# Four-unit routing groups up to unit 20, with the choice of a group spread over three attention steps

## The chip, the cores and the metric

One NeuronCore of a Trainium2 chip runs the whole program. The metric is the device time of one execution in microseconds. Each time is that of a run on the chip; one execution was also recorded by the hardware profiler.

## The reference

Three computations follow each other. First a linear attention with decay, for 4 batches, 8 heads, 768 positions and 48 channels a head:

```
for t in range(S):
    state = alpha[:, :, t, :, None] * state + einsum('bhd,bhe->bhde', k[:, :, t], v[:, :, t])
    y[:, :, t] = einsum('bhd,bhde->bhe', q[:, :, t], state)
```

Then a mixture of experts that takes one expert of 8 for each of the 3072 tokens x of 384 numbers, and last a gated network:

```
logits = x @ w_gate;  e_idx = argmax(logits)
out[mask] = gate_w[mask] * eom[mask, e] * (relu(x[mask] @ w1[e]) @ w2[e])    # mask: e_idx == e
h = (x @ w1) * (x @ w2) @ w3;  result = h @ w_out
```

## The kernel before, in words

The kernel is written for the five engines by hand: each engine has its own instruction list, and semaphores order them. Three stages follow each other.

Attention runs over 24 units of 128 tokens (U = 24; a unit is one chunk of one batch). In step i of its loop VectorE first prepares unit i+1 (`prepare`: a scan `behind` L867, khat L874, a scan `before` L878, qhat L883), then updates the state of unit i (`update`, L889), and then does routing work, if any is due. TensorE's step i computes the scores (L420) and turns khat (L425) of unit i, turns the output of unit i-2 into rows and multiplies it with the gate weights (L465), then attends unit i-1 (L434), adds to the state (L452) and adds the carried state (L442). ScalarE evacuates these results. GpSimd masks the scores in place (L357, two instructions a step), subtracts a third of a weight piece (L319) in steps 5 to 22 to split it into a high and a low part, starts a rounding DMA (L304) every third step, and queues the indirect DMAs (`scatter`, L348) that write the rows of a unit into `sorted_x`, ordered by expert. The DMA queue of SyncE loads alpha, then q and k, then v of each unit, in that order (`load_unit`); each load waits until the buffers of earlier units are free.

Routing is done for groups of units, listed in GROUPS. `choose(n)` on VectorE joins the parts of the logits (L910), finds the largest (L913), compares (L914), marks by a descending number (L915), reduces to ktop (L916), makes the one-hot row hot (L917) and adds the counts in upto (L919), one instruction for each unit of the group. `rank_group(n)` on TensorE (L475, L476) multiplies hot and upto with triangular and full matrices of ones, which gives each token its rank in its expert. `assign(n)` on VectorE (L930 to L933) turns rank and expert into a slot. For a group that ends before unit b, `choose` comes in step b+1, `rank_group` and `assign` in step b+2, and TensorE waits for the slots in step b+3, where the scatters begin too, at most two in a step; those that would come after step 23 are queued behind the loop. The last group, and the assignment of the one before it, are done behind the loop in any case. Each small instruction of `choose` and `assign` waits for the one before it (`turn`). The parts of the logits lie in a ring of 8 units, and ScalarE waits for `joined` before it overwrites one.

Behind the loop TensorE multiplies w3 and w_out in advance (into last_two, L512), while VectorE makes the tables of the experts. SyncE waits until all 24 scatters have landed, clears the end of expert 0, and loads the first sorted tile (L242). From there TensorE runs the 31 expert tiles and the six groups of the last network, nearly all in L512.

Of the kernel before, what the change touches and what calls it, by code (L numbers as in the profile page):

```python
# [5 lines left out]
P = 128  # L6
# [5 lines left out]
ALU = mybir.AluOpType  # L12
# [6 lines left out]
def wait(eng, sem, count):  # L19

    if not isinstance(count, int) or count > 0:
        eng.wait_ge(sem, count)


def build(nc, qk, alpha, v, gate_cols, stream, w3_t, out, E, F, D):
# [22 lines left out]
    sorted_y = nc.dram_tensor("sorted_y", [NT * P, DM], F32, kind="Internal").ap()  # L48
    WO = 2
    FIRST = WO + 4  # L50
    GROUPS = [(0, 4), (4, 8), (8, 12), (12, 14), (14, 16), (16, 18), (18, 20), (20, 22), (22, 24)]
    group_of = [n for n, (a, b) in enumerate(GROUPS) for _ in range(a, b)]
    RING = 8
    PIECES = stream.shape[0]
    SEG = P + 1
    RUN = NP * SEG
# [3 lines left out]
    with ExitStack() as ctx:  # L60
# [12 lines left out]
        def region(limit, *specs):  # L73

            offset, made = base[0], []
            for name, shape, dt in specs:
# [41 lines left out]
            nc.alloc_sbuf_tensor_at(n, s, F32, offset=o) for n, s, o in _packed(base[0] - 4 * 4 * WCOLS + 4 * U * DM, [  # L118
                ("logit", [P, U, 2 * E]), ("parts", [P, RING, NP, 2 * E]), ("top", [P, U]), ("shifted", [P, U, E]), ("key", [P, U, E]),
                ("rev", [P, E]), ("ktop", [P, U]), ("hot", [P, U, E]), ("cmp_", [P, NT, E]),  # L120
# [83 lines left out]
        def _(sp):  # L204
            def load_stage(n):

                wait(sp, stage_used, n - STAGES + 1)
                sp.dma_start(stage[:, n % STAGES, :], stream[n]).then_inc(stage_in[n % STAGES], 16)
# [24 lines left out]
            def clear_end_of(e, landed):  # L233

                row = nc.sync.value_load(free_row[0:1, e:e + 1], min_val=0, max_val=(E + 1) * REG - P)
                sp.dma_start(sorted_x[bass.ds(row, P), :], zero_row[:]).then_inc(landed, 16)
# [6 lines left out]
            for e in range(1, E):  # L243
                clear_end_of(e, other_pads)
            for n in range(FIRST, PIECES):
                load_stage(n)
# [17 lines left out]
        def _(pool):  # L264
# [105 lines left out]

            scatter_step = []
            for u in range(U):
                ready = GROUPS[group_of[u]][1] + 3
                while scatter_step.count(ready) == 2 and ready < U:
                    ready += 1
                scatter_step.append(min(ready, U))
# [20 lines left out]

            pool.wait_ge(slots_made, len(GROUPS) + 1)
            pool.wait_ge(y_out, 16 * NT)
            for c in range(CH):  # L400
                for b in range(B):
                    wait(pool, d_tr, c)
                    i = c * B + b
# [6 lines left out]
        def _(pe):  # L410
            t = nc.tensor

            def scores(i):
                pe.wait_ge(k_scaled, i + 1)
                pe.wait_ge(q_scaled, i + 1)
                wait(pe, att_in, 2 * i)
                for p in range(NP):
                    for r in range(2):
                        half = slice(r * HALF, (r + 1) * HALF)
                        last = t.matmul(ps_s[r][:, p * P:(p + 1) * P], lhsT=khat[half, i % 2, p * P:(p + 1) * P],  # L420
                                        rhs=qhat[half, i % 3, p * P:(p + 1) * P], start=True, stop=True)
                last.then_inc(scored, 1)
                wait(pe, k_nat_in, i)
                for p in range(NP):
                    last = t.transpose(ps_n[:, p * P:(p + 1) * P], khat[:, i % 2, p * P:(p + 1) * P], ident[:])  # L425
                last.then_inc(k_nat, 1)
# [30 lines left out]
            def turn_channels(i):  # L457
                pe.wait_ge(x_t_in, i + 1)
                wait(pe, x_kept, i)
                wait(pe, logits_in, i)  # L460
                if i == 0:
                    pe.wait_ge(gates_in, 16)
                    pe.wait_ge(picked, 2)
                for p in range(NP):
                    last = t.matmul(ps_xn[:, p * SIDE:(p + 1) * SIDE], lhsT=x_t[:, p, :], rhs=turn_gates[:, p, :],  # L465
                                    start=True, stop=True)
                last.then_inc(x_turned, 1)

            def rank_group(n):

                a, b = GROUPS[n]
                pe.wait_ge(counted, n + 1)
                wait(pe, slots_made, n)
                dst = ps_rank[:, 0:(b - a) * E]
                t.matmul(dst, lhsT=later[:], rhs=hot[:, a:b, :].rearrange("p u e -> p (u e)"), start=True, stop=False)  # L475
                last = t.matmul(dst, lhsT=ones[:], rhs=upto[:, a:b, :].rearrange("p u e -> p (u e)"), start=False,  # L476
                                stop=True)
                if b == U:
                    last = t.matmul(ps_total, lhsT=ones[:], rhs=upto[:, U, :], start=True, stop=True)
                last.then_inc(ranked, 1)  # L480

            pe.wait_ge(consts, 5)
            for i in range(U):
                scores(i)
                if i > 1:
                    turn_channels(i - 2)
                wait(pe, updated, i)
                for n, (a, b) in enumerate(GROUPS):
                    if i == b + 3:
                        pe.wait_ge(slots_made, n + 1)  # L490
                for n, (a, b) in enumerate(GROUPS):
                    if i == b + 2:
                        rank_group(n)
                if i > 0:
                    attend(i - 1)
                add_to_state(i)
                if i > 0:
                    add_carried(i - 1)
# [157 lines left out]
            w3_part(7, rear).then_inc(wp_made, 1)  # L656
            pe.wait_ge(weights, PIECES)
            group(0, True)
# [5 lines left out]
        def _(act):  # L664
# [29 lines left out]
            def keep(i):  # L694
                act.wait_ge(x_turned, i + 1)
                both = ps_xn.rearrange("p (n c) -> p n c", n=NP)
                s.copy(x_all[:, i, :].rearrange("p (n c) -> p n c", n=NP), both[:, :, 0:PAIR]).then_inc(x_kept, 1)
                wait(act, joined, group_of[i - RING] + 1 if i >= RING else 0)
                s.copy(parts[:, i % RING, :, :], both[:, :, PAIR:SIDE]).then_inc(logits_in, 1)

# [148 lines left out]
        def _(dve):  # L849
            d = nc.vector  # L850
# [43 lines left out]
            def turn(ins):  # L894

                turns[0] += 1
                ins.then_inc(route, 1)
                dve.wait_ge(route, turns[0])

            def choose(n):  # L900

                a, b = GROUPS[n]
                w = b - a
                lg = logit[:, a:b, 0:E]
                rev_w = rev[:].unsqueeze(1).to_broadcast([P, w, E])

                def each(ap):
                    return ap[:, a:b].unsqueeze(2).to_broadcast([P, w, E])
                dve.wait_ge(logits_in, b)
                d.tensor_reduce(logit[:, a:b, :], parts[:, a % RING:a % RING + w, :, :].rearrange("p u n g -> p u g n"), AX_X,  # L910
                                ALU.add).then_inc(joined, 1)
                dve.wait_ge(joined, n + 1)
                turn(d.tensor_reduce(top[:, a:b], lg, AX_X, ALU.max))  # L913
                turn(d.tensor_tensor(key[:, a:b, :], lg, each(top), ALU.is_ge))  # L914
                turn(d.tensor_tensor(key[:, a:b, :], key[:, a:b, :], rev_w, ALU.mult))  # L915
                turn(d.tensor_reduce(ktop[:, a:b], key[:, a:b, :], AX_X, ALU.max))  # L916
                turn(d.tensor_tensor(hot[:, a:b, :], rev_w, each(ktop), ALU.is_equal))  # L917
                for u in range(a, b):
                    total_of = d.tensor_tensor(upto[:, u + 1, :], upto[:, u, :], hot[:, u, :], ALU.add)  # L919
                    if u < b - 1:  # L920
                        turn(total_of)
                total_of.then_inc(counted, 1)
                dve.wait_ge(counted, n + 1)
# [16 lines left out]
            for i in range(U):  # L940
                if i + 1 < U:
                    prepare(i + 1)
                update(i)
                for n, (a, b) in enumerate(GROUPS):
                    if i == b + 2:
                        assign(n)
                    if i == b + 1:
                        choose(n)

            def h_rest(banks, n, high, low, i):  # L950

# [19 lines left out]

            w3_low_part(0)
            assign(len(GROUPS) - 2)
            choose(len(GROUPS) - 1)
            assign(len(GROUPS) - 1)

            d.scalar_tensor_tensor(free_row[:], rev[:], float(REG), ps_total, ALU.mult, ALU.add).then_inc(route, 1)
# [137 lines left out]
def _packed(start, specs, end):  # L1115

    for name, shape in specs:
        size = 4
        for n in shape[1:]:
            size *= n  # L1120
        yield name, shape, start
        start += size + 31 & ~31
    assert start <= end, (start, end)
# [55 lines left out]
```

## Time and profile before

| | |
|---|---|
| median of 3 runs | 809.33 us (805.73 to 813.04) |
| profiled execution | 809.83 us, its span 808.0 us |
| instructions | 14901 |
| TensorE (PE) busy | 769.8 us, 95% |
| VectorE (DVE) busy | 331.1 us, 41% |
| ScalarE (ACT) busy | 252.6 us, 31% |
| GpSimd (POOL) busy | 247.5 us, 31% |
| mean granted clock of TensorE | 0.987 |

The busy shares are means over the whole span. Attention ends some 158 us after the start, and the expert tiles and the last network fill the rest; what concerns the change lies in the first 171 us. A time is counted from the start of the span. PEld is TensorE's loading of weights, which overlaps its matmuls. Idle time of an engine stands in brackets, with what ended it.

### The profile page before, as it was taken

To read this page: it belongs to the slowest core of one execution; us is meant where nothing else is said; L and a number is where in the kernel's file an instruction comes from. 1 tells how busy PE (TensorE), PEld (TensorE's weight loads), DVE (VectorE), ACT (ScalarE), POOL (GpSimd) and SP (SyncE) were. 2 spreads that over 40 slices of the span, in tenths; PEclk is the share of its full clock that TensorE was granted. 3 is DMA by queue.
4 is the path that set the end of the run, shared out by engine and by line. 5 is a ranking of instruction groups with operands and counts; after the bars stand their busy time and mean duration, and the time that the engine had idled before them with its cause. 6 is when DMAs were issued, how large, how long until landed. Compare 5 with 4: busy or idle time off the path is not lost.

```text
span 808.0 us, 14901 instructions
## 1 busy us (share of the span) xinstructions
PE 769.8 (95%) x5065; PEld 676.9 (84%) x5066; DVE 331.1 (41%) x595; ACT 252.6 (31%) x551; POOL 247.5 (31%) x199
## 2 busy tenths in 40 slices
PE   5978888987999999999999999999999999999998
PEld 4877777876999999999999999888888888888886
DVE  7899999664222222222222224332313323133131
ACT  4655564613222222222223222231212312123120
POOL 3365585514325357535265403200101002000000
PEclk9999999998999999999999999999999999999999
DMA  6877887368738478757487412110100101000001
GB/s 237 314 255 261 281 291 236 111 215 297 237 118 272 141 279 288 241 191 242 158 268 225 140 46 61 44 38 26 41 30 19 42 26 39 30 9 13 26 1 40
DMA packets 43894, 117.67 MB, mean 146 GB/s; under 512 B 5200, under 2 KB 14160, under 8 KB 43856
## 3 DMA queue, kind: packets, MB, share of 16 engines
q1 hardware_dynamic: 19680, 57.97, 21.8%
q0 software_dynamic: 13664, 39.33, 14.2%
q10 hardware_dynamic: 10512, 19.86, 7.1%
q8 instruction: 24, 0.39, 0.2%
q14 instruction: 14, 0.11, 0.0%
HBM read 70.15 MB, written 17.10 MB: 108 GB/s over the span
## 4 chain that ended last, share of the span: by engine, by line
PE 82%; DVE 6%; issue 4%; DMA 4%; ACT 1%; SPq 1%; POOL 0%; ACTq 0%; DVEq 0%; POOLq 0%
PE bank L512 58%; PE last_two L512 11%; PE bank L569 3%; PE bank L420 2%; PE bank L465 2%; DVE behind L867 1%; PE bank L434 1%; PE bank L442 1%; PE bank L543 1%; DVE before L878 1%; DMA al_t<-in_alpha 1%; DMA xn<-sorted_x 1%; PE bank L617 1%; DMA qk_t<-in_qk 1%; PE bank L425 1%
## 5 line engine op out<-in xcount | busy, mean ns | idle before, releaser
L512 PE MATMUL bank<-xdt,wt 128*128 128x512 f32 x648 | 151.5, 390 | 0.0
L512 PEld LDWEIGHTS bank<-xdt,wt 128*128 128x128 f32 x648 | 121.2, 188 | 25.1
L512 PE MATMUL bank<-wt,xt_r 128*128 (+1 forms) x558 | 137.9, 401 | 1.1 <-DVE xt_r L1019 1.1
L512 PE MATMUL bank<-wt,ht_r 128*128 x744 | 136.8, 338 | 0.0
L512 PEld LDWEIGHTS bank<-wt,ht_r 128*128 128x128 f32 x744 | 128.0, 188 | 0.1
L332 POOL TENSOR_TENSOR wt<-stage,wt 128x1536 fp32r<-128x1536 f32 x32 | 112.1, 3504 | 48.7 <-DMA wt<-stage 48.4
L512 PEld LDWEIGHTS bank<-wt,xt_r 128*128 128x128 f32 x558 | 104.5, 192 | 22.2 <-issue 1.3
L954 DVE TENSOR_TENSOR ht_r<-bank,ht_r 128x512 fp32r<-128x512 f32 x62 | 39.9, 686 | 127.4 <-ACT ht_r L722 127.4
L404 POOL DMA_INDIRECT xd<-sorted_y,slot x24 | 24.7, 1030 | 198.2 <-issue 97.4
L512 PE MATMUL bank<-c_r,wp 128*128 128x512 f32 x288 | 66.9, 391 | 0.0
L833 ACT CAST c_r<-c_sb 128x512 fp32r<-128x512 f32 x48 | 29.8, 621 | 111.6 <-DVE c_sb L1094 111.6
L512 PEld LDWEIGHTS bank<-c_r,wp 128*128 128x128 f32 x288 | 54.1, 188 | 11.8
L304 POOL DMA_DIRECT2D wt<-stage x36 | 24.4, 680 | 105.6 <-PE bank L512 73.8
L1019 DVE TENSOR_TENSOR xt_r<-bank,xt_r 128x384 fp32r<-128x384 f32 x31 | 17.3, 557 | 91.4 <-ACT xt_r L763 91.4
L357 POOL TENSOR_SCALAR_AFFINE_SELECT att<-att 128x512 f32<-128x512 f32 x48 | 34.6, 745 | 61.5 <-ACT att L671 61.5
L512 PE MATMUL last_two<-xdt,wt 128*128 128x512 f32 x216 | 52.9, 389 | 0.0
L420 PE MATMUL bank<-qhat,khat 64*128 64x128 f32 x384 | 29.8, 296 | 23.9 <-issue 15.8
L1094 DVE TENSOR_TENSOR c_sb<-bank,a_sb 128x512 f32<-128x512 f32 x24 | 16.6, 692 | 82.5 <-PE bank L512 81.0
L420 PEld LDWEIGHTS bank<-qhat,khat 64*128 64x128 f32 x384 | 25.4, 198 | 28.3 <-issue 28.2
L512 PEld LDWEIGHTS last_two<-xdt,wt 128*128 128x128 f32 x216 | 40.5, 188 | 8.4
L763 ACT CAST xt_r<-bank 128x384 fp32r<-128x384 f32 x31 | 14.8, 479 | 103.8 <-PE bank L543 103.8
L1097 DVE TENSOR_TENSOR c_r<-c_sb,c_r 128x512 fp32r<-128x512 f32 x48 | 33.2, 692 | 33.3 <-ACT c_r L833 33.3
(120 smaller groups left out, 966.0 us busy)
## 6 DMA issues: line engine op xcount, KB each, us to landing
wt<-stage POOLq DMA_DIRECT2D x36, 768.0 KB, 5.5
stage<-in_stream SPq DMA_DIRECT2D x32, 768.0 KB, 5.2
qk_t<-in_qk SPq DMA_DIRECT2D x24, 512.0 KB
al_t<-in_alpha SPq DMA_DIRECT2D x24, 258.5 KB, 4.4
v_nat<-in_v SPq DMA_DIRECT2D x24, 256.0 KB, 4.0
sorted_y<-yn ACTq DMA_DIRECT2D x31, 192.0 KB, 2.1
xn<-sorted_x ACTq DMA_DIRECT2D x30, 192.0 KB, 2.4
stage<-in_stream ACTq DMA_DIRECT2D x6, 768.0 KB, 4.9
```

What stands on the lines that cost most here:

```text
L304: g.dma_start(dst[HI], src).then_inc(rounded[n % 2], 16)
L332: g.tensor_tensor(dst[LO], src, f32(dst[HI]), ALU.subtract).then_inc(weights, 1)
L357: g.affine_select(out=att[:, i % 2, r, :, :], in_=att[:, i % 2, r, :, :], compare_op=ALU.is_ge, fill=0.0, base=0, pattern=[[0, NP], [1, P] ...
L404: g.indirect_dma_start(out=xd[:, b, :], out_offset=None, in_=sorted_y[:, :], in_offset=bass.IndirectOffsetOnAxis(ap=slot[:, i:i + 1], axis=0),
L420: last = t.matmul(ps_s[r][:, p * P:(p + 1) * P], lhsT=khat[half, i % 2, p * P:(p + 1) * P], rhs=qhat[half, i % 3, p * P:(p + 1) * P], star ...
L512: last = t.matmul(dst, lhsT=left(l, c), rhs=right(r, c), start=c == 0 and (l, r) == (HI, HI), stop=c == blocks - 1 and l == LO)
L569: last = t.transpose(ps_t[f // 4][:, f % 4 * P:(f % 4 + 1) * P], hn[:, f * P:(f + 1) * P], ident[:])
L833: s.copy(c_r[:, HI, f, :], c_sb[:, f % 2, :]).then_inc(c_high, 1)
L954: d.tensor_tensor(ht_r[:, n, LO, 4 * m:4 * m + 4, :].rearrange("p c t -> p (c t)"), banks[m][:, :], f32(ht_r[:, n, HI, 4 * m:4 * m + 4, :] ...
L1019: d.tensor_tensor(xt_r[:, LO, :, :].rearrange("p c t -> p (c t)"), ps_x[:, 0:DM], f32(xt_r[:, HI, :, :]).rearrange("p c t -> p (c t)"), AL ...
L1094: d.tensor_tensor(c_sb[:, f % 2, :], ps_ab[f % 2 * 2 + 1][:, :], a_sb[:, f % 2, :], ALU.mult).then_inc(c_made, 1)
L1097: d.tensor_tensor(c_r[:, LO, f, :], c_sb[:, f % 2, :], f32(c_r[:, HI, f, :]), ALU.subtract).then_inc(c_low, 1)
```

## The change

Units 12 to 19 are routed in two groups of four and no longer in four groups of two. A new list CHOSEN names, for each group, the step in which its experts are named: b+2 for groups of four and b+1 for groups of two. `choose` is cut in two: `compare` stays in step b+1, and `name_experts` (from ktop on) goes to step CHOSEN. `rank_group` and `assign` follow in step CHOSEN+1, the wait for the slots and the first scatters in step CHOSEN+2. For the groups of four this is one step later than before, in steps 7, 11, 15, 19 and 23; the group (20, 22) keeps its steps. The scatters of units 0 to 15 come in steps 8 and 9, 12 and 13, 16 and 17, 20 and 21. Those of units 16 to 19, which were in steps 21 and 23 before, come behind the loop, where the last four are.

```
-    GROUPS = [(0, 4), (4, 8), (8, 12), (12, 14), (14, 16), (16, 18), (18, 20), (20, 22), (22, 24)]
+    GROUPS = [(0, 4), (4, 8), (8, 12), (12, 16), (16, 20), (20, 22), (22, 24)]
+    CHOSEN = [b + (2 if b - a == 4 else 1) for a, b in GROUPS]
...
-                ready = GROUPS[group_of[u]][1] + 3
+                ready = CHOSEN[group_of[u]] + 2
...
-                    if i == b + 3:
+                    if i == CHOSEN[n] + 2:
                         pe.wait_ge(slots_made, n + 1)
...
-                    if i == b + 2:
+                    if i == CHOSEN[n] + 1:
                         rank_group(n)
...
-            def choose(n):
+            def compare(n):
...
                 turn(d.tensor_tensor(key[:, a:b, :], key[:, a:b, :], rev_w, ALU.mult))
+
+            def name_experts(n):
+
+                a, b = GROUPS[n]
+                w = b - a
+                rev_w = rev[:].unsqueeze(1).to_broadcast([P, w, E])
                 turn(d.tensor_reduce(ktop[:, a:b], key[:, a:b, :], AX_X, ALU.max))
-                turn(d.tensor_tensor(hot[:, a:b, :], rev_w, each(ktop), ALU.is_equal))
+                turn(d.tensor_tensor(hot[:, a:b, :], rev_w, ktop[:, a:b].unsqueeze(2).to_broadcast([P, w, E]),
+                                     ALU.is_equal))
...
                 for n, (a, b) in enumerate(GROUPS):
-                    if i == b + 2:
+                    if i == CHOSEN[n] + 1:
                         assign(n)
                     if i == b + 1:
-                        choose(n)
+                        compare(n)
+                    if i == CHOSEN[n]:
+                        name_experts(n)
...
             assign(len(GROUPS) - 2)
-            choose(len(GROUPS) - 1)
+            compare(len(GROUPS) - 1)
+            name_experts(len(GROUPS) - 1)
             assign(len(GROUPS) - 1)
```

## Rows read from the trace of the kernel before

**Rows 1.** Chain that ended last, in order of time: start, us, what.

```profile
93.83 1.24 DVE behind L867
...
166.21 5.18 DMA sorted_x<-x_all,slot
```

**Rows 2.** Busy time by stretch: length, PE, PEld, DVE, ACT, POOL, clock, DMA share, GB/s.

```profile
37.74:65.05 27.31, 21.05 (x308) 18.93 (x308) 25.49 (x43) 14.69 (x41) 16.24 (x18) 1.00 0.76 267
65.05:90.81 25.76, 23.05 (x294) 21.15 (x296) 23.48 (x42) 13.88 (x39) 15.67 (x17) 0.87 0.81 276
90.81:116.70 25.89, 22.08 (x328) 19.98 (x327) 24.33 (x53) 14.26 (x41) 15.64 (x18) 1.00 0.80 279
116.70:142.82 26.12, 21.92 (x300) 20.19 (x302) 24.53 (x52) 14.26 (x40) 15.62 (x18) 0.93 0.71 231
```

**Rows 3.** Timeline of VectorE, steps 13 to 15: start, us, instruction.

```profile
90.81 0.36 DVE L889 TENSOR_TENSOR state<-bank,carried 128x192 f32<-128x192 f32 x1 [0.55 <-PE bank L452]
...
92.37 0.19 DVE L916 TENSOR_REDUCE ktop<-key 128x4 f32<-128x32 f32 x1
...
93.73 0.06 DVE L865 MEMSET last_two<- 128x5 f32 x1
...
98.35 0.35 DVE L889 TENSOR_TENSOR state<-bank,carried 128x192 f32<-128x192 f32 x1
...
99.31 0.06 DVE L865 MEMSET last_two<- 128x5 f32 x1
...
103.78 0.35 DVE L889 TENSOR_TENSOR state<-bank,carried 128x192 f32<-128x192 f32 x1
...
106.01 0.06 DVE L865 MEMSET last_two<- 128x5 f32 x1
```

**Rows 4.** Timeline of TensorE: the scores of units 21, 22 and 23, a rank product.

```profile
136.97 1.69 PE L420 MATMUL bank<-qhat,khat 64*128 64x128 f32 x16 [2.15 <-issue]
...
143.60 1.16 PE L420 MATMUL bank<-qhat,khat 64*128 64x128 f32 x16
...
146.07 0.31 PE L475 MATMUL bank<-hot,later 128*128 128x16 f32 x2
...
149.21 1.16 PE L420 MATMUL bank<-qhat,khat 64*128 64x128 f32 x16
```

**Rows 5.** Timeline of VectorE: the additions to upto of groups 0 and 2.

```profile
39.74 2.51 DVE L919 TENSOR_TENSOR upto<-upto,hot 128x8 f32<-128x8 f32 x4
...
92.81 0.77 DVE L919 TENSOR_TENSOR upto<-upto,hot 128x8 f32<-128x8 f32 x4
```

**Rows 6.** Timeline of VectorE, step 12: what it waited for.

```profile
78.49 0.06 DVE L865 MEMSET last_two<- 128x5 f32 x1 [0.37 <-DMA al_t<-in_alpha]
...
80.44 2.66 DVE L874 TENSOR_TENSOR khat<-qk_t,behind 128x512 f32<-128x512 f32 x1 [0.40 <-DMA qk_t<-in_qk]
```

**Rows 7.** khat and qhat over all units (busy, mean ns); then timeline beside GpSimd.

```profile
L874 DVE TENSOR_TENSOR khat<-qk_t,behind 128x512 f32<-128x512 f32 x24 | 25.9, 1079 | 1.8 <-DMA qk_t<-in_qk 1.8
...
L883 DVE TENSOR_TENSOR qhat<-qk_t,before 128x512 f32<-128x512 f32 x24 | 23.3, 971 | 0.8
...
107.48 2.01 DVE L874 TENSOR_TENSOR khat<-qk_t,behind 128x512 f32<-128x512 f32 x1
...
107.65 1.29 POOL L319 TENSOR_TENSOR wt<-stage,wt 128x512 fp32r<-128x512 f32 x1
...
145.47 1.22 POOL L357 TENSOR_SCALAR_AFFINE_SELECT att<-att 128x512 f32<-128x512 f32 x2 [0.58 <-ACT att L671]
```

**Rows 8.** Timeline behind the loop: last update, a slot, scatters 20 and 22.

```profile
153.47 0.36 DVE L889 TENSOR_TENSOR state<-bank,carried 128x192 f32<-128x192 f32 x1 [3.62 <-ACT carried L685]
...
159.19 0.16 DVE L933 SCALAR_TENSOR_TENSOR slot<-ktop,rank 128x2 uint32<-128x2 f32 x1
...
160.15 0.98 POOL L348 DMA_INDIRECT sorted_x<-x_all,slot  x1 [5.43 <-DVE slot L933]
...
164.88 1.03 POOL L348 DMA_INDIRECT sorted_x<-x_all,slot  x1 [2.46 <-DVE slot L933]
```

## The prediction

> **What bounds the kernel now.** I read the page first: TensorE is busy 95% of the span, and its product work (L512) fills the chain from about 193 us on. The change touches nothing there. It can only move the moment at which that block starts, so the question is how long the attention stage in front of it takes, and what ends it.
>
> The chain of waits [rows 1] answers that for the first 190 us. From 93.83 us on its links are VectorE's: the scans and products that prepare the next unit. At 136.97 us [rows 4] the scores of unit 21 start, and from there TensorE's own work is the chain until the last scatter, whose landing (5.18 us) lets the first sorted tile be read. So VectorE's time ahead of scores(21) counts one for one, and its time after that counts only as far as it exceeds TensorE's.
>
> The stretches between state updates 5, 9, 13, 17 and 21 [rows 2] cover four units each and show VectorE busy 91 to 94% in each. Note their lengths: 27.3 and 25.8 us where a group of four is chosen and assigned and nothing else, 25.9 where a group of two comes in as well, 26.1 with two groups of two. I come back to this, because it speaks against a large gain.
>
> **What a group costs on VectorE** [rows 3]. I take the time from one state update to the memset that opens the next preparation, less the update's own 0.35. With the whole choice of a group of four in between: 93.73 - 90.81 - 0.35 = 2.57 us. With the choice of two: 106.01 - 103.78 - 0.35 = 1.88. With an assignment: 99.31 - 98.35 - 0.35 = 0.61; a group of two has the same three instructions, and I take the same. So a unit of routing costs 0.8 us in a group of four and 1.25 in a group of two. Splitting the choice where the reduction to ktop starts (92.37) gives compare = 92.37 - 90.81 - 0.35 = 1.21 and name_experts = 1.36.
>
> A unit with an assignment lasts 103.78 - 98.35 = 5.43 on VectorE, so preparation and its small waits take 4.47. TensorE's unit is of nearly the same length: 149.21 - 143.60 = 5.61 with a rank product in it, whose first two matmuls take 0.31 [rows 4]; some 5.3 without. VectorE therefore bounds every unit that has a choice in it, and hardly any other.
>
> **Term A, routing work ahead of scores(21).** Work of VectorE's steps up to 19 delays these scores. Groups 0 to 2 keep their instructions. Before, steps 15, 17 and 19 choose and 16 and 18 assign: 3 x 1.88 + 2 x 0.61 = 6.86. After, step 17 compares, 18 names and 19 assigns: 1.21 + 1.36 + 0.61 = 3.18. Saved: 3.7 us, all on the chain if nothing else gets late.
>
> **Term B, waits inside the choice of group 0** [rows 5]. The four additions to upto take 0.77 us in group 2 but 2.51 in group 0, where they run beside GpSimd's masks and subtraction. The masks start 1.9 us after a unit's scores (143.60 in [rows 4], 145.47 in [rows 7]). Half a choice starts with the update, which falls close to those scores, and ends 1.2 to 1.4 us later, ahead of the masks. At most 2.51 - 0.77 = 1.74 us are saved; at least nothing, if khat or qhat then meet the same GpSimd work. I take the middle, 0.9.
>
> **Term C, data.** Steps 16 and 20 have no routing after the change, as steps 8 and 12 have none now. There the trace shows waits for alpha and for q and k [rows 6]: 0.37 + 0.40 us at step 12. Two new such steps cost 0 to 2 x 0.77; I take 0.8, since a step that comes from a faster pace meets its loads earlier.
>
> **Term D, GpSimd's masks and VectorE's products** [rows 7]. khat and qhat take 0.69 us when undisturbed, but their means over the 24 units are 1.08 and 0.97, which is 0.67 us of waiting a unit. The instance at 107.48 shows the mechanism: it ends at 109.49, 0.55 us after GpSimd's subtraction (107.65 + 1.29 = 108.94), so it began its work only then. The late masks come from scatters queued ahead of them. The scatters keep two a step, only one step later, at steps 16, 17, 20 and 21 in place of 15, 16, 17, 19, 21 and 23. Steps without routing take such a hit in full: the khat at 80.44 lasts 2.66, 1.97 too much, against 1.32 for the one at 107.48. Two steps (16 and 20) at 0.65 more is 1.3, less what the two groups fewer save. I take 1.0 lost, with bounds from 2 lost to 1 gained.
>
> The Trainium skill, in "SBUF — State Buffer", section "Who interferes with whom", says that a VectorE instruction with two SBUF inputs and a GpSimd instruction that reads SBUF exclude each other for a whole instruction, and that issue order decides which waits. By it term B would come in full, 1.74, since the halves end ahead of the masks; the sum would be 0.8 us better. The same rule speaks against term A, which is the first rival. The row at 107.48 agrees with it.
>
> **Term E, TensorE's clock** [rows 4]. After the 2.15 us that TensorE stands ahead of scores(21), this unit takes 143.60 - 136.97 = 6.63 instead of 5.4, and the mean granted clock of that stretch is 0.93 [rows 2]. If the wait shrinks, up to 1.2 us come back; if a wait of this length turns up in another TensorE-bound unit, 1.2 go. I take 0.
>
> **Term F, the end of attention.** Step 21 now compares (1.21) and 22 names (1.36), where before they chose (1.88) and assigned (0.61). VectorE needs 0.35 + 1.21 + 4.47 = 6.03 ahead of scores(23), TensorE 5.3 to 5.6: 0.5 lost, 0 to 1. The rank product of group (16,20) moves into unit 23, which is TensorE-bound: 0.35 lost. The assignment of this group also moves behind update 23, and delays what follows on VectorE by 0.6 us at most. The step after it, the choice of group (20,22), is not what scatter 20 waits for last: its rank product stands behind the last unit's products on TensorE. I take nothing, and 0.6 as the bound.
>
> The scatters of units 16 to 19 move to the very end, so that eight follow each other there, not four [rows 8]. Their slots come with the assignment at about 153.47 + 0.35 + 0.61 = 154.4, and GpSimd issues 160.15 - 159.35 = 0.8 us after a slot is written, so at 155.2. At 1.33 us each (166.21 in [rows 1] less 164.88) the four end at 160.5, scatter 20 starts 0.4 us late, and 21 is done by 163.2. Scatter 22 has to wait for its slot until 164.88 in any case. GpSimd's idle 5.43 and 2.46 us are the cover; without it these four cost 5.2 us.
>
> **Sum.** 3.7 + 0.9 - 0.8 - 1.0 + 0 - 0.5 - 0.35 = 1.95 us by the values taken. The upper ends (A in full, B 1.74, C 0, D 1.0 gained, E 1.2, F 0.35 lost) give 7.3, the lower ones (A in full, B 0, and 1.5, 2, 1.2 and 1.95 lost by C, D, E and F) come to 2.95 lost, though they hardly meet. I also walked the units one by one with each started by the later of VectorE and TensorE; in that walk the waits for data (C) were absorbed by the waits of D, as both run at the same time in khat, and 5.3 us came out. I settle between the two, on 3.3, nearer to the sum, whose terms have rows. The profiled run took 809.83 with a span of 808.0, so it would come to 806.5 and a span of 804.7. Its time is 0.5 above the median of the runs shown, 809.33, from which 3.3 leads to 806.0.
>
> **Rival 1: the time saved turns into other waits (809.3).** For it: the stretch from 65.05, with one group of four, is 0.3 us shorter than that from 116.70 with two groups of two [rows 2], although VectorE's routing in it is 1.8 us less (3.18 against 4.98). And a khat that has to sit out GpSimd's subtraction ends at the same moment however early it is ready. By the skill's rule of exclusion (same page and section) this is what happens wherever GpSimd starts first, and the trace agrees at 107.48. Against it: GpSimd's masks themselves follow TensorE's scores, so an earlier unit brings earlier masks; and the wait in the longest of the four stretches (term B, 1.74) is one that this change takes away.
>
> **Rival 2: much more (799.5).** If the masks fall clear of khat and qhat in most units, the waits of term D shrink from 0.67 to 0.1 to 0.4 a unit, some 4 us over units 7 to 21, on top of A (3.7), B and E in part (2.1): 9.8 us. Against it: the subtraction stays on GpSimd in every step up to 22.
>
> **Rival 3: slower, by the eight scatters (814).** The scatter issued at 166.21 lands 5.18 us later, and one was issued 1.3 us before it. If that landing means that the queue takes 2.6 us a scatter and not 1.3, eight from 155.2 on end at 176.0 instead of 171.4: 4.6 us late, and with the gain absorbed as in rival 1, 814; with half of it, 812. It decides from a scatter that takes more than (171.4 - 155.2) / 8 = 2.0 us in the queue. Against it: scatter 22 and 23 leave 1.33 us apart with the two before them some 3.4 us ahead, so a queue of 2.6 us a scatter would be the exception and most of the landing latency. That the change doesn't do what it says is next to excluded, since group bounds and steps are fixed when the program is built.
>
> **How the numbers follow.** Forecast (1.5 to 7 us faster) 0.60, rival 1 0.22, rival 2 0.10, rival 3 0.08. One per cent, 8 us, is about what a measurement of this kernel tells from no change; the three runs shown spread over 7.3 us. Faster by more than that: most of rival 2 and a little of the forecast, 0.10. Slower: the worst of rival 3 and chance, 0.05. The range leaves out half of rival 2 and the worse part of rival 3: 800.5 to 811.5.
>
> **What the profile after would show.** For a group of four, update-to-memset times of 1.6 and 1.7 us at two steps in place of one of 2.9; scores(21) near 132 us (A and B), the additions to upto at 0.8 us in all groups; khat and qhat means no lower than now (D); eight scatters after 150 us, with GpSimd still idle ahead of scatter 22 (F). I am wrong if scores(21) stays near 137, or if the last scatter lands later than 171.5.

## The result and the profile after

| | median | runs | ratio to before, 95% interval |
|---|---|---|---|
| before | 809.0 us (804.72 to 813.9) | 12 | |
| after | 800.45 us (797.28 to 802.13) | 12 | 0.9893 (0.9869 to 0.9917) |

The change makes the kernel 8.6 us faster; forecast were 3.3, and the measured median lies just under the range's lower end of 800.5. Two further comparisons of the changed kernel, beside other runs of before, gave 0.9910 (0.9879 to 0.9941) and 0.9898 (0.9856 to 0.9941). The profiled execution has a span of 797.1 us, 10.9 less than before.

The first view is the table of stretches of the kernel after, cut like that of [rows 2] at the state updates 5, 9, 13, 17 and 21 (columns as there).

```profile
38.77:63.74 24.97, 20.82 (x308) 18.86 (x308) 21.58 (x43) 14.68 (x41) 15.35 (x17) 1.00 0.83 287
63.74:87.22 23.48, 22.33 (x308) 20.30 (x308) 21.70 (x43) 14.09 (x40) 14.93 (x16) 0.93 0.84 277
87.22:112.78 25.56, 22.17 (x308) 20.14 (x308) 24.44 (x42) 14.43 (x41) 15.57 (x18) 0.93 0.82 285
112.78:136.15 23.37, 20.82 (x308) 18.86 (x308) 22.25 (x43) 13.74 (x40) 15.88 (x18) 1.00 0.77 272
```

The four stretches were 27.3, 25.8, 25.9 and 26.1 us, together 105.1; they are 25.0, 23.5, 25.6 and 23.4 now, together 97.4. VectorE is busy 86 to 96% of them. So the gain arises in the attention stage, and 4.6 of these 7.7 us in its first half, where the number of groups is the same as before.

The timeline of VectorE and GpSimd after the change, loop steps 17 to 19 (start, us, instruction), answers to [rows 3, 7]:

```profile
112.47 1.26 POOL L349 DMA_INDIRECT sorted_x<-x_all,slot  x1 [0.17 <-issue]
112.78 0.34 DVE L890 TENSOR_TENSOR state<-bank,carried 128x192 f32<-128x192 f32 x1
...
114.04 0.98 POOL L349 DMA_INDIRECT sorted_x<-x_all,slot  x1 [0.31 <-issue]
...
114.42 0.06 DVE L866 MEMSET last_two<- 128x5 f32 x1
...
115.02 1.24 POOL L358 TENSOR_SCALAR_AFFINE_SELECT att<-att 128x512 f32<-128x512 f32 x2
...
115.89 2.16 DVE L875 TENSOR_TENSOR khat<-qk_t,behind 128x512 f32<-128x512 f32 x1
116.22 1.27 POOL L320 TENSOR_TENSOR wt<-stage,wt 128x512 fp32r<-128x512 f32 x1
...
119.83 0.35 DVE L890 TENSOR_TENSOR state<-bank,carried 128x192 f32<-128x192 f32 x1
...
120.53 0.77 DVE L927 TENSOR_TENSOR upto<-upto,hot 128x8 f32<-128x8 f32 x4
121.45 0.06 DVE L866 MEMSET last_two<- 128x5 f32 x1
...
121.87 1.22 POOL L358 TENSOR_SCALAR_AFFINE_SELECT att<-att 128x512 f32<-128x512 f32 x2 [3.86 <-ACT att L672]
...
122.92 0.72 DVE L875 TENSOR_TENSOR khat<-qk_t,behind 128x512 f32<-128x512 f32 x1
123.07 1.70 POOL L320 TENSOR_TENSOR wt<-stage,wt 128x512 fp32r<-128x512 f32 x1
```

Compare costs 114.42 - 112.78 - 0.34 = 1.30 us here and name_experts 121.45 - 119.83 - 0.35 = 1.27, against 1.21 and 1.36 forecast. Three things are to be seen in these rows. The additions to upto are over (121.3) before GpSimd's masks begin (121.87). After name_experts the masks come when GpSimd has waited 3.86 us for ScalarE. khat starts at 122.92, while the second mask still runs and 0.15 us ahead of the subtraction at 123.07; it is not held, and the subtraction takes 1.70 us instead of 1.27. After compare the masks come right behind two scatters, without a gap. Here too khat starts while the second mask runs, at 115.89, and 0.33 us ahead of the subtraction at 116.22. But it lasts 2.16 us and ends at 118.05, 0.56 us after the subtraction, so it let the subtraction pass. The khat of 107.48 in [rows 7] is a case of this kind: it too starts ahead of the subtraction, at 107.65, and sits it out.

For the start of the step rows of TensorE (scores of units 21, 22 and 23; compare [rows 4]):

```profile
131.02 1.16 PE L421 MATMUL bank<-qhat,khat 64*128 64x128 f32 x16 [0.31 <-issue]
136.33 1.16 PE L421 MATMUL bank<-qhat,khat 64*128 64x128 f32 x16 [0.20 <-issue]
143.38 1.16 PE L421 MATMUL bank<-qhat,khat 64*128 64x128 f32 x16 [1.94 <-issue]
```

Scores(21) start 5.95 us earlier than before and scores(23) 5.83. Behind the loop GpSimd's rows (scatters 16, 20, 22 and 23) and the chain show what became of the eight scatters [rows 8]:

```profile
149.64 0.99 POOL L349 DMA_INDIRECT sorted_x<-x_all,slot  x1 [3.19 <-DVE slot L941]
...
155.01 0.98 POOL L349 DMA_INDIRECT sorted_x<-x_all,slot  x1 [0.30 <-issue]
...
159.43 1.04 POOL L349 DMA_INDIRECT sorted_x<-x_all,slot  x1 [2.15 <-DVE slot L941]
160.77 0.98 POOL L349 DMA_INDIRECT sorted_x<-x_all,slot  x1 [0.30 <-issue]
```

```profile
160.77 4.08 DMA sorted_x<-x_all,slot
```

From update 23 to the last scatter before: 166.21 - 153.47 = 12.74 us; after: 160.77 - 147.97 = 12.80. The six scatters ahead of unit 22's fit, with 2.15 us to spare, and the landing is not longer.

**How much of the 10.9 us is the kernel's.** The first profile gives 5.4 us up to the last scatter and 5.5 behind it. Second profiles of both kernels part the two. The wait for the second sorted tile and the first product of tile 1, in the first and in the second profile of before:

```profile
190.65 0.55 PE L543 MATMUL bank<-ident,xn 128*128 128x128 f32 x3 [3.07 <-DMA xn<-sorted_x]
...
193.13 7.04 PE L512 MATMUL bank<-wt,xt_r 128*128 x18 [1.06 <-DVE xt_r L1019]
```

```profile
191.92 0.55 PE L543 MATMUL bank<-ident,xn 128*128 128x128 f32 x3 [1.68 <-DMA xn<-sorted_x]
...
194.15 4.40 PE L512 MATMUL bank<-wt,xt_r 128*128 x18 [0.81 <-DVE xt_r L1019]
```

The same kernel shows both pictures, so the long wait and the slow product belong to the execution and not to the kernel. Update 23 came at 153.47 and 156.47 us before, and at 147.97, 146.95 and 146.06 after; the means differ by 8.0 us. The rest of the span was 654.5 and 650.3 before, 649.1, 651.2 and 650.3 after. The gain of the medians, 8.6 us, is thus attention's, within what these few profiles scatter.

### The profile page after: what moved, and what is told of

Its sections match the earlier page's. It is cut to its first block, busy times and chain, and to the rows that moved or that the text cites. A ratio compares the mean times of both kernels' runs of the same rounds, so it can differ in the third digit from the quotient of the medians.

```text
span 797.1 us, 14869 instructions
## 1 busy us (share of the span) xinstructions
PE 766.4 (96%) x5057; PEld 674.0 (85%) x5058; DVE 326.1 (41%) x577; ACT 252.5 (32%) x551; POOL 247.2 (31%) x199
## 3 DMA queue, kind: packets, MB, share of 16 engines
q0 software_dynamic: 13664, 39.33, 14.4%
## 4 chain that ended last, share of the span: by engine, by line
PE 88%; DMA 4%; issue 3%; DVE 3%; SPq 1%; ACT 0%; POOL 0%; ACTq 0%; DVEq 0%; POOLq 0%
PE bank L513 59%; PE last_two L513 11%; PE bank L570 3%; PE bank L421 3%; PE bank L435 2%; PE bank L443 2%; PE bank L466 2%; DMA al_t<-in_alpha 2%; PE bank L426 1%; PE bank L544 1%; PE bank L453 1%; PE bank L618 1%; DVE behind L868 1%; DVE khat L875 1%; DMA xn<-sorted_x 1%
## 5 line engine op out<-in xcount | busy, mean ns | idle before, releaser
L513 PE MATMUL bank<-wt,xt_r 128*128 (+1 forms) x558 | 135.4, 396 | 0.7 <-DVE xt_r L1030 0.7
L513 PEld LDWEIGHTS bank<-wt,xt_r 128*128 128x128 f32 x558 | 102.9, 189 | 21.4 <-issue 1.1
L405 POOL DMA_INDIRECT xd<-sorted_y,slot x24 | 24.4, 1018 | 198.2 <-issue 97.4
L421 PE MATMUL bank<-qhat,khat 64*128 64x128 f32 x384 | 31.6, 309 | 21.4 <-issue 13.2
L421 PEld LDWEIGHTS bank<-qhat,khat 64*128 64x128 f32 x384 | 27.0, 210 | 25.8 <-issue 25.7
L513 PEld LDWEIGHTS last_two<-xdt,wt 128*128 128x128 f32 x216 | 40.5, 188 | 8.4
L774 ACT COPY yn<-bank 128x384 f32<-128x384 f32 x31 | 14.9, 480 | 99.0 <-PE bank L513 95.8
```

The lines of the kernel that those rows point to most:

```text
L405: g.indirect_dma_start(out=xd[:, b, :], out_offset=None, in_=sorted_y[:, :], in_offset=bass.IndirectOffsetOnAxis(ap=slot[:, i:i + 1], axis=0),
L513: last = t.matmul(dst, lhsT=left(l, c), rhs=right(r, c), start=c == 0 and (l, r) == (HI, HI), stop=c == blocks - 1 and l == LO)
```

## The experiments

The tables further down use one quantity from each profile's timeline: the time from one state update on VectorE to the next, called a step, and named by the update that ends it. It holds the routing that the loop does in the step before and the preparation of the loop step of its own name: the choice of group 0, in loop step 5, lies in step 6.

**1. The parts of the change, one by one.**

```
 groups_only:  CHOSEN = [b + 1 for a, b in GROUPS]            # new groups, choice in one piece
 split_only:   GROUPS = [(0, 4), (4, 8), (8, 12), (12, 14), (14, 16), ... (22, 24)]   # old groups, spread
```

> The new groups of four up to unit 20, but each choice in one piece in step b+1, as before the change. Theory 1 (term A, VectorE's work ahead of scores(21)): most of the attention gain is here; scores(21) start at 133 to 134 us (137.0 before, 131.0 after the change), ratio 0.995. Rival (the split is what pays, since it takes the choice out of the way of GpSimd's masks and of the rank product): scores(21) stay at 136 or later and the ratio is 0.998 to 1.002. In both, the additions to upto of group 0 still last over 2 us, since its choice still runs into the masks.

> The old groups (three of four, six of two), with the choice of the first three spread over two steps and their assignment one step later. Theory 1 (terms B and D): 1 to 2 us of attention come from here, scores(21) at 135 to 136, ratio 0.997 to 0.999; the additions to upto of group 0 fall to 0.8 us. Rival (the split is what pays): scores(21) at 133 or earlier, ratio 0.993 or less.

| kernel | median | ratio, 95% | updates 5 to 14 | updates 14 to 22 |
|---|---|---|---|---|
| before, two profiles | | | 60.6, 62.8 | 50.7, 50.4 |
| groups_only | 811.84 | 1.0013 (0.9981 to 1.0045) | 61.6 | 53.1 |
| split_only | 802.69 | 0.9931 (0.9902 to 0.9961) | 55.0 | 51.8 |
| after, three profiles | 800.45, 801.80, 799.45 | 0.9893, 0.9910, 0.9898 | 56.0, 56.0, 54.2 | 48.4, 48.5, 47.6 |

Theory 1 fell. Scores(21) start at 139.50 us in groups_only and at 131.93 in split_only, as the rivals said. The groups alone give nothing, and the spread alone most of the gain. The groups pay where the choice is spread: from update 14 to 21, split_only takes 44.7 us and the changed kernel 41.4, 41.4 and 40.5. In the medians this is not told apart: the changed kernel is 0.9 us ahead of split_only in the comparison that ran both, and the intervals overlap. Update 14 parts the stretches unevenly, as the spread moves name_experts of group 2, 1.3 us, from ahead of it to behind it. The timeline of groups_only at step 18 shows why the groups alone give nothing:

```profile
119.14 0.35 DVE L890 TENSOR_TENSOR state<-bank,carried 128x192 f32<-128x192 f32 x1
...
121.14 2.51 DVE L927 TENSOR_TENSOR upto<-upto,hot 128x8 f32<-128x8 f32 x4
121.18 1.22 POOL L358 TENSOR_SCALAR_AFFINE_SELECT att<-att 128x512 f32<-128x512 f32 x2 [4.38 <-ACT att L672]
122.37 1.26 POOL L320 TENSOR_TENSOR wt<-stage,wt 128x512 fp32r<-128x512 f32 x1
...
123.73 0.06 DVE L866 MEMSET last_two<- 128x5 f32 x1
...
127.67 0.35 DVE L890 TENSOR_TENSOR state<-bank,carried 128x192 f32<-128x192 f32 x1
```

A whole choice of four reaches its additions 2.0 us after the update, when the masks begin, and the additions last until both masks and the subtraction are over: 2.51 us in place of 0.77. They wait one by one. In the chain of the kernel before, the last three of the four additions of group 0 stand singly, each ending with one GpSimd instruction (two masks from 39.78, the subtraction from 40.97 to 42.23):

```profile
39.94 0.50 DVE upto L919
40.46 0.56 DVE upto L919
41.05 1.21 DVE upto L919
```

In all five groups of four of groups_only it was 2.51 to 2.66 us, and the step 8.5 to 8.7. In before, this happened to group 0 in both profiles, to group 1 in full in one of them and to group 2 in neither. Halves of a choice took 0.77 in every profile. Whole choices can escape too: in late_groups, below, all three took 0.77, as the masks began 0.64 to 0.66 us after the additions in groups 0 and 1 and not 0.04.

**2. The two kernels again.**

```
 before_again, after_again (run in two comparisons, the second as after_third): no edit
```

> The changed kernel, unchanged, for a second profile. If the 5.5 us that the tail of attention and the first tiles gave in the first profile beyond the scores of unit 23 belong to the kernel, the wait for the second sorted tile is again about 1 us and the first product of tile 1 takes 4.4 us. If they are chance, one of the two profiles of this kernel and of the kernel before shows the other picture: a wait of 3 us and a product of 7 us.

> The kernel before, unchanged, for a second profile. If the picture belongs to the kernel: again a wait of about 3 us for the second sorted tile and a first product of tile 1 of 7.0 us at the lower clock. If it is chance: a wait of 1 us and 4.4 us here. The ratio is 1 within 0.003.

> The changed kernel a third time, to compare with the runs beside it: ratio 0.990.

Ratios 0.9910 and 0.9898 for after, 1.0022 (0.9982 to 1.0062) for before. The picture behind the loop was chance, as told above: in before_again the wait for the second tile is 1.68 us and the product takes 4.40, in after_again 1.75 and 4.40.

**3. Is it GpSimd that the additions wait for?**

```
                     for t in range(3):
                         step_of = third_step[n] + t
+                        if step_of in (6, 10, 14, 18, 22):
+                            step_of += 1
```

In those steps GpSimd does no subtraction, and in the steps behind them two.

> The kernel with new groups in one piece, in which GpSimd's subtraction of steps 6, 10, 14, 18 and 22 comes one step later, so that only the masks lie beside the choice of a group of four. If the additions to upto wait for GpSimd's instructions, theory 2: they fall from 2.5 us to 1.2 us, as only the masks (1.2 us) are left, and the step of the choice from 8.5 to 7.3 us. If something else holds them (the semaphore chain, the ring of logits): they stay at 2.5 us.

Ratio 0.9978 (0.9942 to 1.0014). The timeline at the choice of group 0:

```profile
38.76 0.34 DVE L894 TENSOR_TENSOR state<-bank,carried 128x192 f32<-128x192 f32 x1
...
40.76 1.48 DVE L931 TENSOR_TENSOR upto<-upto,hot 128x8 f32<-128x8 f32 x4
40.79 1.22 POOL L358 TENSOR_SCALAR_AFFINE_SELECT att<-att 128x512 f32<-128x512 f32 x2 [2.51 <-ACT att L676]
...
42.38 0.06 DVE L870 MEMSET last_two<- 128x5 f32 x1
```

With the subtraction gone, the additions take 1.48 us (1.47 and 1.48 in groups 1 and 2); the last but one ends with the masks. The steps last 7.57 in place of 8.5. That is what theory 2 said, to 0.3 us. In groups 3 and 4 the masks of the step before came late, behind two scatters, and here the comparison L915 of the other kernels (L919 here) was caught by three GpSimd instructions in a row:

```profile
114.54 1.24 POOL L358 TENSOR_SCALAR_AFFINE_SELECT att<-att 128x512 f32<-128x512 f32 x2
...
115.30 2.92 DVE L919 TENSOR_TENSOR key<-logit,top 128x32 f32<-128x32 f32 x1
115.73 1.27 POOL L320 TENSOR_TENSOR wt<-stage,wt 128x512 fp32r<-128x512 f32 x1
116.95 1.22 POOL L358 TENSOR_SCALAR_AFFINE_SELECT att<-att 128x512 f32<-128x512 f32 x2
```

It starts while the masks from 114.54 run, and ends at 118.22, 0.05 us after the last of the subtraction and two masks that follow, though each of these began after it was due. The Trainium skill says in "SBUF — State Buffer", section "Who interferes with whom", that a VectorE instruction with two SBUF inputs and a GpSimd instruction that reads SBUF exclude each other, and that the order of issue decides who waits. That they exclude each other agrees with the rows in both directions: VectorE waits here, and GpSimd's subtraction takes 1.70 instead of 1.27 where khat comes first. The order does not hold for the comparison at 115.30, which was due 0.43 us before the subtraction and still came after it; here the measurement decides.

In time this kernel is not told apart from before: what the shorter additions give, the steps with late masks take (9.58 us for steps 18 and 22).

**4. The cut or the later place?**

```
 whole_later (on split_only):
-                    if i == b + 1:
-                        compare(n)
                     if i == CHOSEN[n]:
+                        compare(n)
                         name_experts(n)
 scatter_later (on before):
-                ready = GROUPS[group_of[u]][1] + 3
+                ready = GROUPS[group_of[u]][1] + 4
```

> The old groups; the first three are chosen in one piece in step b+2, with rank, assignment and scatters one step later, exactly where the spread version has them. Only the cut of the choice is missing against the run with the spread alone (0.993). Theory 3 (the cut itself pays: a whole choice runs on into GpSimd's masks and holds khat back, its halves do not): steps 7, 11 and 15 (preparation after the choice) last 7.4 to 8.6 us and the ratio is 0.998 to 1.002. Rival (the later place pays, since the scatters meet other steps): ratio 0.993 to 0.995.

> The kernel before with each group's scatters one step later and nothing else. Theory 2: the step behind the first scatters no longer has late masks twice; steps 8 and 12 fall from 6.3 and 7.1 us to 5.5, and the first 14 updates come 1 to 2 us earlier; ratio 0.998. Rival (the later scatters only shift the waits): step 8 at 5.5 but steps 9 and 10 longer by as much, ratio 1.000.

whole_later: 1.0021 (0.9994 to 1.0047); its steps 7, 11 and 15 last 8.54, 8.53 and 8.54, and the additions 2.51, 2.51 and 2.52. It differs from split_only (0.9931, 0.9902 to 0.9961) by the cut alone, and the intervals do not touch. scatter_later: 0.9965 (0.9930 to 1.0001). Steps 8 and 12 fell to 5.0 and 5.6 as expected, but step 9 rose to 7.8, step 14 to 9.6 (additions to upto of 3.43 us), and updates 5 to 14 took 61.6 us. In the steps the rival holds: later scatters mostly shift the waits. The ratio leaves open whether they give nothing or some 3 us. The cut pays, at this place. A cut with the scatters where they were was not run: with the choice spread over two steps the slots come a step later, and so do the scatters.

**5. The late groups alone.**

```
+    CHOSEN = [b + (2 if b - a == 4 and b > 12 else 1) for a, b in GROUPS]
```

> The new groups; only (12,16) and (16,20) have their choice spread, groups 0 to 2 are chosen in one piece as before. Theory 2 (the spread pays because a choice of four in one piece ends in GpSimd's mask and subtraction, and because the scatters come one step later; fewer groups give only some 2 us in steps 14 to 22): updates 14 to 22 take 48.5 us (50.6 before), ratio 0.997. Rival (the two parts need each other and the gain is one for the whole): ratio 0.993 or less. Second rival (fewer groups give nothing): 1.000.

Ratio 0.9993 (0.9961 to 1.0025). Updates 14 to 22 took 48.4 us, the 2 us less that theory 2 gave, but the kernel did not become measurably faster. Updates 5 to 14, with the whole choices, took 59.6, against 54.2 to 56.0 in the changed kernel. No addition to upto waited there: so what the spread saves is more than this wait. In the profile unit 23 ran with TensorE partly at its lower clock (mean granted clock 0.73 in step 23, against 1.00 in after): the scores took 1.63 us after a wait of 1.95,

```profile
146.56 1.63 PE L421 MATMUL bank<-qhat,khat 64*128 64x128 f32 x16 [1.95 <-issue]
```

and step 23 lasted 6.36 us, where it is 4.45 in before and 4.78 in after. TensorE also waited 5.54 us for the second sorted tile, more than in any profile of before or after. So 4.3 us of attention are gained from update 5 to update 22 and 1.9 lost again at once. Whether most executions of late_groups lose so much behind update 22 stays open, and with it why the ratio is 0.9993. The lost clock is not special to this kernel: pads_two_queues, below, whose attention is that of the changed kernel, lost the clock in unit 23 too (step 23: 6.28).

**6. The load of the second tile.**

```
-            for e in range(1, E):
+            for e in range(1, 4):
                 clear_end_of(e, other_pads)
+            for e in range(4, E):                                # on ScalarE's queue
+                row = nc.scalar.value_load(free_row[0:1, e:e + 1], ...)
+                act.dma_start(sorted_x[bass.ds(row, P), :], zero_row[:]).then_inc(other_pads, 16)
```

> The changed kernel with four of the seven clearings of expert ends issued by ScalarE's queue and not all by SyncE's, since these seven issues (7 us) stand ahead of the load of the second sorted tile. If this load is what TensorE waits for at tile 1: it is issued 3 us earlier, the wait of 1 to 1.8 us is gone, and the ratio is 0.987 to 0.989. If the loads of weights that share the time decide its landing: no change against the changed kernel, 0.990.

Ratio 0.9894 (0.9835 to 0.9953), from four executions: as for the changed kernel, but the interval takes in the forecast of 0.987 to 0.989 as well. The profile decides against it. The load was issued at 183.47 us, 6 us later than in after (177.43), not 3 earlier, and TensorE waited 3.10 us for the tile. SyncE's loads of weights now start at 170.72 us and not at 173.22, ahead of ScalarE's four clearings at 172.15; whether they hold these back was not tested.

**7. What is left: two scatters a step.**

```
-                while scatter_step.count(ready) == 2 and ready < U:
+                while scatter_step.count(ready) == 1 and ready < U:
```

> The changed kernel with one scatter a step, not two: units 0 to 15 in steps 8 to 23. Theory 3 (what is left of long steps are those behind two scatters, where GpSimd's two masks, subtraction and two scatters, 5.5 us and more, do not fit into a step and the next masks come late): with one scatter GpSimd needs 4.2 us, steps 9, 14, 18 and 22 fall from 7.1 us to 5.7, updates 5 to 22 come 3 to 5 us faster, ratio 0.985 to 0.988. Rival (khat and qhat meet the subtraction in any case): steps of 5.3 rise to 6 and the ratio stays at 0.990.

> The kernel before with one scatter a step, not two. Theory 3: some 3 us faster, ratio 0.996, as the choices in one piece are still there and cost 7.4 to 8.5 us each. Rival (late masks are all that matters, and the spread pays only through them): ratio 0.990 or less.

| kernel | median | ratio, 95% | steps 9, 14, 18, 22 |
|---|---|---|---|
| after_third | 799.45 | 0.9898 (0.9856 to 0.9941) | 7.13, 7.56, 7.05, 7.05 |
| one_scatter | 793.32 | 0.9828 (0.9773 to 0.9882) | 5.59, 5.58, 5.59, 5.58 |
| one_scatter_before | 806.38 | 0.9966 (0.9943 to 0.9989) | 6.83, 8.54, 6.84, 6.83 |

This is the fastest version, 16.2 us under before and 6.1 under the changed kernel; each of the two has four executions in this comparison, and their intervals overlap slightly. Updates 5 to 22 took 96.2 us, against 101.8 to 104.5 in the three profiles of after. Both are a little more than theory 3 gave. Its rows at step 18:

```profile
108.02 0.34 DVE L890 TENSOR_TENSOR state<-bank,carried 128x192 f32<-128x192 f32 x1
...
110.06 1.22 POOL L358 TENSOR_SCALAR_AFFINE_SELECT att<-att 128x512 f32<-128x512 f32 x2 [1.09 <-ACT att L672]
...
111.13 0.69 DVE L875 TENSOR_TENSOR khat<-qk_t,behind 128x512 f32<-128x512 f32 x1
111.24 1.71 POOL L320 TENSOR_TENSOR wt<-stage,wt 128x512 fp32r<-128x512 f32 x1
...
113.00 0.69 DVE L884 TENSOR_TENSOR qhat<-qk_t,before 128x512 f32<-128x512 f32 x1
113.61 0.35 DVE L890 TENSOR_TENSOR state<-bank,carried 128x192 f32<-128x192 f32 x1
```

GpSimd is idle for 1.09 us ahead of the masks: they now follow ScalarE, not the scatters. khat is ahead of the subtraction by 0.11 us and undisturbed, and qhat comes when it is over. The busy time of khat over all units fell to 19.7 us and that of qhat to 22.2. No khat or qhat of this profile sits out masks and subtraction. On the kernel before, the same edit gives only 0.3%, as theory 3 had it: late masks matter most once the choice is no longer in the way.

## Why the prediction was wrong

**The sign, the stage and the work saved were right, the size was not**: 8.6 us against 3.3. From update 5 to update 23, the profiles of before take 116.7 us on average and those of after 108.3: 8.4 us. By the prediction's own steps:

- **Term B (0.9 us, at most 1.74)** is the step that failed: it is what spreading the choices gives, and that was 5 to 6 us. The spread alone (split_only) has a ratio of 0.9931, which is 5.6 us with an interval of 3.2 to 7.9. In the profiles it gives 5.8 from update 5 to 16, a stretch in which both kernels do the same routing (74.6 on average against 68.8). The term looked at the additions of group 0 alone, in one profile, and at nothing else that the halves move. Steps 6 and 7 and steps 10 and 11, a choice of four and the step behind it, gave 4.2 us together. Of this 2.8 is the waiting of the additions, which the second profile of before shows in full in group 1 too. Steps 8 and 12, where the first scatters no longer come, gave 2.4, steps 9 and 13 0.2; steps 14 and 15 lost 0.9. In before and groups_only a whole choice of four whose additions wait in full takes 13.9 to 14.4 us with the step behind it, and one whose additions do not wait 12.9 to 13.0 (before, late_groups). In the three profiles of after two steps with halves take 11.2 to 12.4 in groups 0 and 1, 12.6 in group 3 and 13.0 to 13.9 in group 2. Where no late mask and no load falls into it, a step with half a choice takes 5.6: its khat starts just ahead of GpSimd's subtraction and its qhat just behind it.
- **Term A (3.7 us, routing ahead of scores(21))** was counted rightly, but it holds only where the choice is cut. Between split_only and after, which differ by the groups alone, updates 14 to 21 give 3.6 us. Uncut groups of four give nothing there (groups_only: 44.6, before 44.4), since each then waits 1.7 us for GpSimd.
- **Term C (0.8 lost)**: between updates 14 and 22 the profiles of after show waits for loads of 0, 0.62 (q and k, step 15) and 0.66 us (alpha, step 17), and none ahead of step 21. The term was some 0.4 too large.
- **Term D (1.0 lost)** came to 0 in the sum. khat and qhat together were busy 49.1 and 47.5 us before, 49.1, 47.4 and 47.4 after. Steps without routing do take a late mask in full: in step 17 the qhat lasts 2.12, 2.12 and 1.69 us. But the number of such hits was not higher.
- **Term E (0)** hid two changes. In both profiles of before unit 21 is at the lower clock (scores of 1.69 and 2.08 us, step 21 of 6.03 and 6.02), in all three of after at the full one (1.16; 5.30 and 5.31): 0.7 us came back. On the other side TensorE now waits 1.94 us ahead of scores(23). The three profiles of after kept the clock there; pads_two_queues, with the same attention, lost it and 1.5 us with it.
- **Term F**: the rank product in unit 23 cost 0.33 (step 23: 4.78 against 4.45), as forecast, and the eight scatters nothing. Step 22 grew from 6.20 to 7.05, 0.85 against the 0.5 taken.
- **The sum**: the unit-by-unit walk gave 5.3 us for attention, and the first profile 5.4 at the last scatter. This is partly luck, since over all profiles update 23 comes 8.0 us earlier. The forecast leaned away from the walk to a sum whose term B had only one row. One profile of before was also no safe base: its update 23 lies 3.0 us ahead of that of the second profile.

**Rival 1** (the time saved turns into other waits) is what happens to groups_only, and for that reason its argument from [rows 2] was sound for uncut groups. The row at 107.48, which it takes as a case of GpSimd starting first, has only the masks ahead of khat; the subtraction starts 0.17 us behind it and still goes first. **Rival 2** (much more, when masks fall clear of khat and qhat) gave 799.5 and was near in number to the result, which was luck: the waits of khat and qhat did not shrink. Its mechanism is nearer to that of one_scatter, where khat and qhat together were busy 41.9 us and not 47.4. **Rival 3** did not occur: there were 2.15 us to spare.

## What to carry to other kernels

When two engines exclude each other on some instructions, a long chain of tiny instructions on one costs more than its own time as soon as it reaches into the other's window. Cut it so that each piece ends before that window opens, and ask where the large instructions behind it then fall. Count the fixed work of the other engine in each step against the step's length. By the rows from 112.47 to 117.49, two scatters, two masks and the subtraction keep GpSimd occupied for 5.0 us, and in every third step a rounding DMA comes on top. That leaves no slack in a step of 5.4 us, and the masks behind two scatters came late. One scatter less a step gave another 0.7%. And a term that comes from one instance needs the same instance in a second profile.

## What the runs showed of the hardware

VectorE and GpSimd's masks and subtraction exclude each other here, but who goes first depends on what GpSimd did before. In the 14 profiles, 155 times a khat or qhat starts while a pair of masks runs and the subtraction follows right behind. In 103 of them GpSimd had stood idle for 0.5 us or more, waiting for ScalarE, when the masks began. Each time VectorE got in ahead of GpSimd's next instruction: khat or qhat took 0.69 to 1.17 us, and in the 42 cases in which it came less than 1 us ahead of the subtraction, this took 1.70 to 1.76 us. In the other 52 the masks followed other work of GpSimd without a gap, and each time VectorE waited until the subtraction was over: 1.96 to 2.81 us. The two profiles with one scatter a step have no such case. Why the gap decides is not shown. The comparison at 115.30 is of the second kind.

Waits of TensorE of nearly the same length had different ends. After 1.95 us ahead of unit 23 the scores took 1.16 us in the second profile of after, 1.63 in late_groups and 2.08 in pads_two_queues; after 2.10 ahead of unit 21 in split_only 1.16, after 2.15 and 2.16 in before 1.69 and 2.08. The mean granted clock of step 23 was 1.00 in after and 0.73 in late_groups and pads_two_queues.
